# The first two head pairs of a fused retention and FFN kernel in a PE order of their own

## What was changed

```diff
-            if n in (1, 3):
-                load_v_tails(sp, n // 2)
+            if n in (2, 3):
+                load_v_tails(sp, n - 2)
...
+        def copy_tails(m, made):
+            act.wait_ge(s_tr, made)
+            act.activation(tailT[m % 3][:, :, :].rearrange("p w t -> p (w t)"), ps_ts[:, LAST:LAST + P],
+                           ACT.Copy).then_inc(s_trc, 1)
...
+                before = 3 * m if m != 1 else 2
                 for step, w in ((1, 1), (2, 0)):
-                    act.wait_ge(s_tr, 3 * m + step)
+                    act.wait_ge(s_tr, before + step)
                     act.activation(qkT[m % 3][:, w, :], ps_T[w][:, :], ACT.Copy).then_inc(s_trc, 1)
...
+                if m == 1:
+                    copy_tails(0, 5)
+                if m:
+                    copy_tails(m, 3 * m + 3)
...
-                pe.wait_ge(s_trc, 3 * m)
+                pe.wait_ge(s_trc, 3 * m if m > 1 else 2)
...
+        def tail_transpose(m):
...
+            if m == 1:
+
+                pe.wait_ge(s_trc, 5)
...
-            pe.wait_ge(s_trc, 3 * m + 3)
+            pe.wait_ge(s_trc, 3 * m + 3 if m else 2)
...
+        transposes(0)
+        chunk_products(0)
+        busy(FILLING)
+        transposes(1)
+        tail_transpose(0)
+        scores(0)
+        tail_transpose(1)
+        chunk_products(1)
+        tail_scores(0)
+        busy(FILLING)
+        for n in range(ALL):
             if n + 2 < ALL:
                 transposes(n + 2)
-            if 0 <= n + 1 < ALL:
+                tail_transpose(n + 2)
+            if n + 1 < ALL:
                 scores(n + 1)
                 tail_scores(n + 1)
...
```

More of the change, by code:

```diff
@@ L587, in _ @@
                     act.wait_ge(s_o, m - 2)
+                before = 3 * m if m != 1 else 2
                 for step, w in ((1, 1), (2, 0)):
-                    act.wait_ge(s_tr, 3 * m + step)
+                    act.wait_ge(s_tr, before + step)
                     act.activation(qkT[m % 3][:, w, :], ps_T[w][:, :], ACT.Copy).then_inc(s_trc, 1)
-                act.wait_ge(s_tr, 3 * m + 3)
-                act.activation(tailT[m % 3][:, :, :].rearrange("p w t -> p (w t)"), ps_ts[:, LAST:LAST + P],
-                               ACT.Copy).then_inc(s_trc, 1)
+                if m == 1:
+                    copy_tails(0, 5)
+                if m:
+                    copy_tails(m, 3 * m + 3)
             if n >= 1 and n - 1 + DEEP < ALL:
@@ L686, in transposes @@
             last.then_inc(s_tr, 1)
+        def tail_transpose(m):
+            b, j = m // PAIRS, m % PAIRS
             if b:
@@ L774, in outputs @@
             last.then_inc(s_o, 1)
-        for n in steps():
+        transposes(0)
[9 more added lines that the diff above has]
+        for n in range(ALL):
             if n + 2 < ALL:
                 transposes(n + 2)
-            if 0 <= n + 1 < ALL:
+                tail_transpose(n + 2)
+            if n + 1 < ALL:
                 scores(n + 1)
                 tail_scores(n + 1)
-            if n >= 0:
-                from_states(n)
-                tail_outputs(n)
+            from_states(n)
+            tail_outputs(n)
             if n + 2 < ALL:
                 chunk_products(n + 2)
[L787 to L790, removed]
+            outputs(n)
             if n >= ALL - 2:
```

## What the kernel has to compute

```python
# retention: batch 4, heads 8, sequence 576, head_dim 64
scores = scale * q @ k.T
gamma  = 1 - 2 ** (-5 - h)
ret    = scores * where(rel >= 0, gamma ** rel, 0)     # rel = query position - key position
x      = (ret @ v), as [B*S = 2304, H*D = 512]
# first FFN (512 -> 1536 -> 512)
x = ((x @ w_a) * (x @ w_b)) @ w_out
# mixture of 8 experts (512 -> 1024 -> 512), one expert chosen for each token
out[mask] = gate_w[mask] * (relu(x[mask] @ w1[e]) @ w2[e])
```

## Where the time went without the edit

| | us |
|---|---|
| median of 3 runs | 788.86 |
| lowest, highest | 787.63, 789.26 |
| the profiled execution | 789.16 |
| its span in the trace | 787.3 |
| PE busy in the span | 773.8 (98%) |
| DVE, ACT, POOL busy | 430.0, 226.7, 86.1 |

### Its profile

How to read it: one execution, slowest core, us unless ns; L and a number is a source line. 1 busy time by engine, 2 the same in 40 slices (tenths; PEclk the granted TensorE clock), 3 DMA queues, 4 the chain that set the end, 5 groups by cost and what they waited for, 6 DMA issues and landing times.

```text
span 787.3 us, 14659 instructions
## 1 busy us (share of the span) xinstructions
PE 773.8 (98%) x4987; PEld 707.3 (90%) x4989; DVE 430.0 (55%) x927; ACT 226.7 (29%) x425; POOL 86.1 (11%) x122
## 2 busy tenths in 40 slices
PE   7999999999999999999999999999999999999996
PEld 4888899999999999999999999999989898998984
DVE  2666553333334388888567888885873532443221
ACT  2333333222323322232234222234212331422110
POOL 2544000000000000000002000000022122030211
PEclk8999999999999999999999999999999999999998
DMA  9998132222121212212352212241224432150000
GB/s 214 241 216 160 42 135 80 62 58 80 40 81 40 81 56 65 80 40 80 121 189 81 80 57 63 80 142 60 82 57 172 137 105 103 37 180 13 29 27 16
DMA packets 101950, 72.45 MB, mean 92 GB/s; under 512 B 46350, under 2 KB 87438, under 8 KB 101776
## 3 DMA queue, kind: packets, MB, share of 16 engines
q1 hardware_dynamic: 82256, 51.44, 24.3%
q0 software_dynamic: 4544, 16.33, 6.1%
q10 hardware_dynamic: 15104, 4.08, 2.9%
HBM read 63.14 MB, written 9.74 MB: 93 GB/s over the span
## 4 chain that ended last, share of the span: by engine, by line
PE 97%; DMA 1%; DVE 0%; SPq 0%; issue 0%; POOL 0%; POOLq 0%; DVEq 0%
PE wide L1363 38%; PE bank L1382 19%; PE bank L2018 14%; PE bank L262 13%; PE bank L707 2%; PE wide L772 2%; PE wide L739 2%; PE bank L762 1%; PE bank L679 1%; DMA qk_tail<-in_k_dram 1%; PE bank L684 1%; PE wide L310 1%; PE wide L1394 1%; PE bank L399 1%; PE bank L720 0%; PE wide L663 0%
## 5 line engine op out<-in xcount | busy, mean ns | idle before, releaser
L1363 PE MATMUL wide<-x,wh 128*128 128x384 f32 x1136 | 289.3, 335 | 0.0
L1363 PEld LDWEIGHTS wide<-x,wh 128*128 128x128 f32 x1136 | 206.9, 188 | 6.1
L1363 PE MATMUL wide<-x,wl 128*128 128x384 f32 x568 | 190.7, 336 | 0.0
L1363 PEld LDWEIGHTS wide<-x,wl 128*128 128x128 f32 x568 | 106.6, 188 | 0.0
L1094 DVE TENSOR_TENSOR hid<-wide,a_sb 128x384 f32<-128x384 f32 x71 | 39.8, 561 | 98.8 <-PE wide L1363 58.3
L969 ACT ACTIVATE hh<-hid 128x384 fp32r<-128x384 f32 x72 | 37.8, 525 | 179.7 <-DVE hid L1094 173.1
L1382 PE MATMUL bank<-wh,hl 128*128 128x512 f32 x216 | 85.5, 396 | 0.0
L1382 PE MATMUL bank<-wl,hh 128*128 128x512 f32 x216 | 85.3, 395 | 0.0
L1382 PE MATMUL bank<-wh,hh 128*128 128x512 f32 x216 | 84.5, 391 | 0.0
L262 PE MATMUL bank<-xTh,expert_whl 128*128 128x384 f32 x320 | 82.3, 336 | 0.0
L2018 PE MATMUL bank<-expert_whl,hTh 128*128 128x512 f32 (+1 forms) x256 | 80.8, 397 | 0.0
(11 more groups left out here) (300 smaller groups left out, 938.4 us busy)
## 6 DMA issues: line engine op xcount, KB each, us to landing
expert_raw<-in_moe_w_dram SPq DMA_DIRECT2D x12, 1024.0 KB, 5.4
raw<-in_moe_w_a_dram SPq DMA_DIRECT2D x36, 256.0 KB, 3.3
raw<-in_moe_w_b_dram SPq DMA_DIRECT2D x36, 256.0 KB, 3.8
raw<-in_moe_w_out_dram SPq DMA_DIRECT2D x36, 256.0 KB, 2.7
q_nat<-in_q_dram SPq DMA_DIRECT2D x16, 256.0 KB, 5.0
k_nat<-in_k_dram SPq DMA_DIRECT2D x28, 128.0 KB, 5.0
x_rows<-x POOLq DMA_DIRECT2D x2, 1548.0 KB, 7.0
v_nat<-in_v_dram ACTq DMA_DIRECT2D x22, 128.0 KB, 4.7
```

Source lines behind the costliest of these rows:

```text
L1363: last = pe.matmul(ps[:, 0:HALF], w[par][m][:, P * t:P * t + P], x[:, g, part, t, cols], start=(k0 == 0), stop=(k0 == 3 * KD - 1))
```

## Expected

The start was taken to lose time to PE's 2.7 us idle time and a slow clock, with PE the bound afterwards. 789.16 - 5.0 + 0.1 = 784.3, stated as 784.2; own range 783.8 to 784.7, whole range 783.1 to 786.1.

## On the chip

About level: a run takes 0.37% less time than it did.

Over 20 executions each, the changed kernel takes 785.77 us (median; 785.16 to 789.70), the kernel before 788.77 (787.47 to 792.73). The ratio is 0.9963, with a 95% interval of 0.9951 to 0.9975: 2.9 us faster by the ratio. Forecast was 784.2, in a range of 783.1 to 786.1. The profiled execution has a span of 783.9 us and takes 785.76; before it was 787.3 and 789.16.

The account below looks back on a forecast made before the run.

Parts of the forecast that it names:

- The idle time and the slow stretch: Start: the 2.7 us wait before pair 0's tail transpose goes, clock stays 1.00; pair 2's transposes at 15.3 to 15.9, not 21.09.
- PE's own sum from T(0) to T(2): Start: PE's work from pair 0's transposes to pair 2's, summed without load waits, runs from 8.17 to 15.31.
- What is late next: Transposes of pairs 3 and 4 wait for POOL's k decays, starting at 20.6 and 25.6; loads give up 0.7 of 5.7 us.
- The loads before it hold the same bytes as before: Ahead of pair 3, v tails only change places with pair 2's loads, so its k decay stays ready at 20.56.
- a sign of its own: Prediction is wrong if DMA of pairs 3 and 4 moves by more than a microsecond either way.
- Rival A: Earlier v load of pair 5 delays pair 4's transposes to 26.2 to 26.8; time 784.8 to 785.4; chance 0.17.
- Rival B: Start: the clock falls at 11.4 anyway, costing 2.5 us; gain 3.1 us, time 786.1; chance 0.09.
- Rival C: Loads from pair 2 on land up to 1 us earlier; gain 5.7 us, time 783.5; chance 0.10.
- D: PE outruns loads at pairs 3 and 4, clock falls at both waits; slower by 5.5 us, 794.7; chance 0.02.
- E: A later stage starts by something that doesn't move with PE, giving the gain back; time 788; chance 0.02.
- The v tails of batch 0: Moved behind v of pair 2, they land at 19.2, PE wants them at 17.8 or later; cost 0, at most 1.4 us.

Follow-up runs that it names:

- warm_half: The changed kernel with its 19 first dummies of 512 columns cut into 38 of 256: 785.74 us.
- order_only: The changed kernel with the v tails of batch 0 left at their old place, behind v of pair 1: median 785.83 us, against 785.47 for the changed kernel.
- again: The changed kernel run once more, unchanged, for a second trace: median 785.47 us over 10 executions.
- third: The changed kernel run a third time, unchanged, for one more trace: median 786.20 us.
- before_filled: The kernel before with 12 dummies in PE's idle time ahead of pair 0's tail transpose: median 786.60 us, ratio to before 0.9987 (0.9969 to 1.0004).
- before_again: The kernel before run once more, unchanged, for a second trace: the profiled execution took 791.51 us.
- one_fill: The changed kernel with batch 1's q and k tails behind k of pair 3, its v tails behind v of pair 4, and no second five dummies: median 784.86 us.
- vt_only: The kernel before with only the v tails moved behind v of pair 2: median 788.80 us, ratio to before 0.9989 (0.9973 to 1.0005).

## Afterwards

### Why the prediction was right, and where it wasn't

**The idle time and the slow stretch** went as forecast: no wait in front of L710, 1.00 from 9 to 20 us, and PE's own sum from T(0) to T(2) is right to 0.12 us. T(2) is at 16.2 to 16.3 in three traces, for 15.3 to 15.9, as T(0) starts at 9.1 to 9.2 and not at 8.17: the loads of pair 0 were early in the one trace that I had. The wait at T(3) swallows this, whatever its size: in warm_half T(2) came at 15.67, and T(3) waited the longer, to 21.75.

**"What is late next" is the step that was mis-sized.** The mechanism was right: T(3) waits for POOL's k of pair 3. Its term was taken from one execution, 20.56, and is 21.4 to 22.0; T(3) came at 21.5 to 22.1 for 20.6. The sum said that the loads give up 0.7 of 5.7 us. They give up 1.4 to 2.0: at T(4) the shift is 4.3, 3.7 and 3.8 us (30.61 less 26.33, 26.95 and 26.82), for 5.0. In the first trace 0.9 more goes between T(6) and T(7). "The loads before it hold the same bytes as before" was true and not enough, since order_only, with SP's old order, has the same 21.93. The bytes came later at the same order: of four traces with PE's order of before the one that I had is the earliest by 1.2 us. PE's instruction fetch, which I hadn't thought of, may add to it; that part is open.

By a sign of its own the forecast did worse than by its time. It was to be wrong if the loads of pairs 3 and 4 moved by more than a microsecond, and `k_dec` of pair 3 moved by 0.8, 1.5 and 1.3.

**The time** is 1.6 above the 784.2 and outside the forecast's own 783.8 to 784.7. It lies in the whole range only because that was drawn up to 786.1 for a fall of the clock, which didn't come. That is luck.

**Where the gain comes from** I had half right. I gave 2.9 of the 5.7 us to the clock and 2.7 to the idle time, and took the profiled execution (789.16, long slow stretch) for typical. Of 103 executions of before the 40 at 0.995 or 0.996 take 1.9 more than the 16 without a fall (788.06 against 786.13). 3.4 us at half speed at the start give such a mean clock. The third group is a mixture: the long stretch alone (789.16, 3.0 more), the fall at the experts, and both a stretch at the start and that fall (791.51; 17 of the 47 lie above 790.5). The 16 take only 0.4 more than the changed kernel in its first group, by sets 0.6 in again and nothing in third. So of 2.9 us of median some 2.5 are the clock, by comparison of groups and not by a trace of each, and the rest is what T(3) leaves of the order. before_filled says the same from the other side.

**Rival A** (v of pair 5 delays T(4)) didn't come. T(4) starts 4.84 us after T(3) in all three traces, the length of a step, so PE and not the decay sets it. The two queues share the engines, as the Trainium skill has it ("DMA: Bandwidth & Descriptors", section "Issuing engines are not separate DMA queues"), but the late T(3) gave k of pair 4 its time: its decay was ready at 25.93, T(4) came at 26.33. The sign that the prediction set for A, POOL's k decay of pair 4 later than 24.51, did come (24.88, 24.63 and 25.01), but before_again, with v of pair 5 issued at 26.21, has 25.00 too. T(4) at 26.3 to 27.0 is near the time that A foretold, but comes from T(3). **Rival B** (the clock falls all the same) didn't come either: in 42 executions none has 0.995 or 0.996, and three traces have 1.00 throughout the start. The 8 at 0.992 to 0.994 probably belong to the fall at 553 to 556 us that before_again and one_fill show; no trace of the changed kernel itself is of that group, so a long stretch at the start isn't excluded for some of them. **Rival C** (loads sooner) was wrong in its sign. **D and E** have nothing in the traces; the waits at T(3) were 0.4 to 1.0 and the clock held. The v tails of batch 0 (at most 1.4 us late) cost nothing.

### What to carry to other kernels

An idle time of PE can cost less in itself than through the clock behind it; fill it with dummies first, in one line, and see how much of a reordering's gain is already there. Read the terms of a sum that are arrivals of loads from more than one execution: here one moved by 0.8 to 1.9 us, nearly all by which the forecast missed. Group many executions by their mean clock before their medians are compared.

### What the runs showed of the hardware that was not expected

- The clock falls with PE busy all the time, as the profile counts it. In before_again it fell at 555.6, with PE busy 4.00 of 4.00 us in the rows ahead. In that stretch PE's matmuls L1394 have 8 columns each, 8 of them to a group of 0.8 us. The Trainium skill ("TensorE: Matmul & The Clock Gate", section "Why this matters for your kernels") advises to avoid idle gaps of PE; in this stretch there was none, so the trace goes beyond it. In 12 of 14 traces the same stretch is at 1.00. Executions of the changed kernel in the group that probably has this fall, 8 of 42, take 3 us more. That the narrow matmuls are the cause isn't shown: no run here tried wide ones in that place.
- The same program has the clock fall at the start for 6.8 us (first trace), for 3.4 us (before_again), or, by a mean clock of 0.998 in 16 of 103 executions, not at all. One profile of it is a draw among three.
- A fetch of 16 KB of PE's instructions goes through the DMA engines of the loads. In nine traces of the table above an SP issue beside it takes 0.6 to 1.0 us longer, in vt_only none does.
